# A two-layer kernel on one core: a small load moved, layer one's side work re-ordered, and the last unit cut into halves

**Profile.** The page is one execution under the profiler, slowest core; times in us unless marked ns, Lnnn a source line. Parts: engine busy times, 40 slices in busy tenths (PEclk is TensorE's granted clock), DMA queues, the critical chain, the costliest instruction groups (busy, mean ns, idle before and its releaser), DMA issues.

```text
span 996.0 us, 11869 instructions
## 1 busy us (share of the span) xinstructions
PE 987.8 (99%) x4390; PEld 822.4 (83%) x4390; DVE 750.8 (75%) x778; ACT 734.0 (74%) x1015; POOL 171.5 (17%) x180
## 2 busy tenths in 40 slices
PE   8999999999999999999999999999999999999998
PEld 7988888888888888888888888888888888888886
DVE  5877678578677766845668798888888878878786
ACT  6876867767767767676777787787787778678764
POOL 3413144233233310001101101201110110110000
PEclk9999999999999999999999999999999999999999
DMA  8533333324344140053430011110200201100112
GB/s 201 124 70 74 85 95 97 113 67 117 121 112 101 71 115 1 1 206 130 166 120 14 1 43 22 21 43 4 40 11 34 43 0 40 31 13 1 22 22 40
DMA packets 158568, 65.45 MB, mean 66 GB/s; under 512 B 138860, under 2 KB 148014, under 8 KB 158510
## 3 DMA queue, kind: packets, MB, share of 16 engines
q1 hardware_dynamic: 152734, 48.27, 20.2%
q0 software_dynamic: 3616, 15.73, 4.1%
q10 hardware_dynamic: 2160, 0.70, 0.3%
HBM read 40.70 MB, written 23.99 MB: 65 GB/s over the span
## 4 chain that ended last, share of the span: by engine, by line
PE 98%; DVE 1%; DMA 0%; ACT 0%; issue 0%; POOL 0%; POOLq 0%; DVEq 0%
PE S L1189 51%; PE U L1176 42%; PE U L1141 4%; DMA extra<-in_lower_bound_dram 0%; PE S L1229 0%; PE U L1107 0%; DVE H L932 0%; PE S L1099 0%; DVE G L937 0%; DVE V L804 0%; ACT extra L619 0%; ACT extra L624 0%; DVE keep L1092 0%; ACT extra L547 0%; DVE keep L959 0%
## 5 line engine op out<-in xcount | busy, mean ns | idle before, releaser
L1189 PE MATMUL S<-G,W_down 128*128 128x512 f32 (+2 forms) x2280 | 560.2, 387 | 0.0
L1189 PEld LDWEIGHTS S<-G,W_down 128*128 128x128 f32 x2280 | 427.9, 188 | 85.4
L1176 PE MATMUL U<-VF,W_up 128*128 128x512 f32 (+1 forms) x1848 | 459.9, 388 | 0.1
L1176 PEld LDWEIGHTS U<-VF,W_up 128*128 128x128 f32 x1848 | 346.4, 188 | 71.6 <-DVE H L919 0.9
L602 ACT ACTIVATE keep<-U 128x512 f32<-128x512 f32 (+1 forms) x352 | 208.9, 594 | 215.6 <-PE U L1176 215.5
L937 DVE TENSOR_TENSOR G<-H,G 128x1024 fp32r<-128x1024 f32 (+3 forms) x208 | 238.4, 1147 | 97.1 <-ACT G L651 96.6
L651 ACT ACTIVATE G<-H 128x1024 fp32r<-128x1024 f32 (+3 forms) x208 | 200.4, 986 | 4.5 <-DVE H L932 2.0
L932 DVE SCALAR_TENSOR_TENSOR H<-H,extra 128x1024 f32<-128x1024 f32 (+1 forms) x96 | 116.4, 1213 | 45.2 <-ACT extra L629 40.1
L919 DVE TENSOR_TENSOR H<-U,keep 128x1024 f32<-128x1024 f32 (+1 forms) x88 | 107.2, 1219 | 49.5 <-ACT keep L602 48.8
L911 DVE TENSOR_TENSOR H<-U,keep 128x1024 f32<-128x1024 f32 (+1 forms) x88 | 106.8, 1213 | 36.3 <-PE U L1176 35.9
L613 ACT ACTIVATE H<-H 128x1024 f32<-128x1024 f32 x80 | 84.4, 1055 | 0.0
(11 more groups left out here) (91 smaller groups left out, 398.4 us busy)
## 6 DMA issues: line engine op xcount, KB each, us to landing
ready_up<-G POOLq DMA_DIRECT2D x8, 896.0 KB, 3.9
W_up<-ready_up SPq DMA_DIRECT2D x8, 896.0 KB, 6.4
extra<-in_f_logit_dram SPq DMA_DIRECT2D x44, 128.0 KB, 3.2
extra<-in_x_dram SPq DMA_DIRECT2D x44, 128.0 KB, 3.2
middle<-sent SPq DMA_DIRECT2D x22, 256.0 KB, 3.4
V<-middle SPq DMA_DIRECT2D x5, 1024.0 KB, 4.9
out_dram<-extra SPq DMA_DIRECT2D x40, 128.0 KB, 2.7
ready_down<-G POOLq DMA_DIRECT2D x8, 512.0 KB, 2.9
```

Of the source, the lines that this page charges most:

```text
L1176: mm = nc.tensor.matmul(U[:, bank, 0:w], w_form(j, wp, a), v_form(stage, vp, b), start=fresh and i == 0, stop=i == 2, skip_group_check=True)
L1189: return nc.tensor.matmul(S[:, 2 * d + h, 0:w], W_down[:, j, wp, at], g_of(u, e, gp)[:, h * w:(h + 1) * w], start=j == 0 and e == 0 and k ...
```

**Starting point.**

| | before |
|---|---|
| median of 3 runs | 996.93 us (996.49 to 997.83) |
| the profiled execution: its own time, its span | 997.88 us, 996.0 us |
| TensorE (PE) busy | 987.8 us, 99% |
| VectorE (DVE) busy | 750.8 us, 75% |
| ScalarE (ACT) busy | 734.0 us, 74% |
| GpSimd (POOL) busy | 171.5 us, 17% |
| chain that ended last | PE 98%, DVE 1% |
| granted TensorE clock | 0.999 |
| named waits of PE: for the identity matrix, for `lower_bound` | 1.5 us, 1.5 us |
| named waits of PE: L1107, L1259, L1099 | 0.5 us, 0.3 us, 0.2 us |

**Reference program.**

```python
sig = 1.0 / (1.0 + np.exp(-f_logit))
f = lower_bound + (1.0 - lower_bound) * sig
i = 1.0 - f
for t in range(S):
    h = f[:, t] * h + i[:, t] * x[:, t]
    y[:, t] = h
# layer one
h = y @ w_in                      # 256 -> 2048
g = np.maximum(0.01 * h, h)
y = g @ w_out                     # 2048 -> 256
# layer two, other weights
h = y @ w_in
g = np.where(h >= 1, h, np.where(h <= -1, 0.0, (h + 1) ** 2 / 4))
out = g @ w_out
```

**Modification.**

- `lower_bound` is loaded by SyncE's queue as its first transfer, no longer by GpSimd's after the identity matrix.
- The low part of the first input weights (`w_plain(0, LO)`) is made by GpSimd, no longer by VectorE.
- In layer one ScalarE makes the high parts of the two "double" blocks of the stage ahead in units j = 3 and 4 instead of 4 and 5; VectorE makes their low parts in 4 and 5 instead of 5 and 6, and does the first half of each scan right after `drive` (end of units 2 and 5), the second at the start of units 3 and 6. `sum_early` stays at the start of VectorE's unit 4, and `transpose_f` at the end of unit 3.
- GpSimd's preparation of layer two's weights is paced by units 3, 8, 11, 16, 19, 24, 27, 32 instead of 3, 6, 9, ..., 24.
- In unit 16, products 1 and 2 change places.
- The last unit is worked on by halves of its 960 tokens by ScalarE and VectorE, and TensorE's last output products follow the halves.

```diff
-W2_FIRST, W2_STEP = 3, 3
+W2_UNITS = (3, 8, 11, 16, 19, 24, 27, 32)
...
+            sp.dma_start(rows[:, :], lower_bound.rearrange("(k p) -> k p", p=P)).then_inc(s_rows, 16)
             load_first(sp, f_logit, stage_f, 0, slice(0, 2), s_f0[0])
             load_first(sp, f_logit, stage_f, 1, slice(0, GROUPS), s_f0[1])
             sp.wait_ge(s_x0[0], 16)
...
-            pool.dma_start(rows[:, :], lower_bound.rearrange("(k p) -> k p", p=P)).then_inc(s_rows, 16)
 
             pool.wait_ge(s_raw_in[0], 16)
             nc.gpsimd.tensor_copy(w_plain(0, HI), raw[0][:, 0:4 * P]).then_inc(s_w_first_high, 1)
+            pool.wait_ge(s_w_first_high, 1)
+            nc.gpsimd.tensor_tensor(w_plain(0, LO), raw[0][:, 0:4 * P], w_plain(0, HI).bitcast(f32), ALU.subtract
+                                    ).then_inc(s_w_up, 1)
             pool.wait_ge(s_v0, KH)
...
-                pool.wait_ge(s_product, len(PRODUCTS) * (W2_FIRST + W2_STEP * pair + step))
+                pool.wait_ge(s_product, len(PRODUCTS) * (W2_UNITS[pair] + step))
...
-                if j in (4, 5):
-                    (double_high if ahead < STAGES1 else double2_high)(ahead, j - 4)
+                if ahead < STAGES1 and j in (3, 4):
+                    double_high(ahead, j - 3)
+                if ahead == STAGES1 and j in (4, 5):
+                    double2_high(ahead, j - 4)
...
+            def end_ramp(h):
+                act.wait_ge(s_sum, 2 * (END - PLAIN) + end_part(0, h))
+                if h == 0:
+                    act.wait_ge(s_bent, chunk(END - 1 - SECOND, 0))
+                nc.scalar.activation(part_of(square_of(END, 0), h), part_of(h_of(END, 0), h), ACT.Relu,
+                                     bias=half[:, 0:1], scale=0.5).then_inc(s_ramp, 1)
+
+            def end_square(h):
+                act.wait_ge(s_ramp, END - SECOND + h + 1)
+                nc.scalar.activation(part_of(square_of(END, 0), h), part_of(square_of(END, 0), h), ACT.Square
+                                     ).then_inc(s_square, 1)
+
+            def end_bend(h):
+                act.wait_ge(s_clip, END - SECOND + h + 1)
+                nc.scalar.activation(part_of(square_of(END, 1), h), part_of(square_of(END, 1), h), ACT.Square,
+                                     bias=half[:, 0:1], scale=0.5).then_inc(s_square, 1)
+
+            def end_high(e, h):
+                act.wait_ge(s_bent, 2 * (END - SECOND) + end_part(e, h))
+                q = 2 * (END - LAG) + e
+                act.wait_ge(s_down, chunk_end(LAG + (q - G_RING2) // 2, (q - G_RING2) % 2))
+                nc.scalar.activation(part_of(g_of(END, e, HI), h), part_of(h_of(END, e), h), ACT.Copy
+                                     ).then_inc(s_g_high, 1)
+
+            keep_product(END, BANK_A, KEEP_M1, 1)
+            bend(END - 1)
+            keep_product(END, BANK_D, KEEP_M5, 3)
+            g_high(END - 1, 0)
+            g_high(END - 1, 1)
+            keep_product(END, BANK_A, KEEP_U2, 4)
+            end_ramp(0)
+            end_square(0)
+            act.wait_ge(s_sum, 2 * (END - PLAIN) + end_part(1, 0))
+            keep_product(END, BANK_A, KEEP_U3, 7)
+            end_bend(0)
+            end_high(0, 0)
+            end_ramp(1)
+            end_high(1, 0)
+            end_square(1)
+            end_bend(1)
+            end_high(0, 1)
+            end_high(1, 1)
...
-                dve.wait_ge(*((s_w_high, 2 * pair) if pair else (s_w_first_high, 1)))
+                dve.wait_ge(s_w_high, 2 * pair)
...
-            weights_low(0)
             plain_low(0, 0)
             plain_low(0, 1)
+            dve.wait_ge(s_w_up, 1)
             weights_low(1)
...
-                if inputs and j == 3:
-                    scan(ahead, 0)
+                if inputs and j in (3, 6):
+                    scan_half(ahead, j // 3 - 1, 1)
+                    scan_carry(ahead, j // 3 - 1)
                 if inputs and j == 4:
                     sum_early(ahead)
-                if inputs and j == 6:
-                    scan(ahead, 1)
                 if u > PLAIN:
                     g_low(u - 1, 1)
                 add_second_chunk(u)
                 if u in (PLAIN, PLAIN + 2):
                     weight_sums_low(6 + (u - PLAIN) // 2)
-                if inputs and j == 5:
-                    double_low(ahead, 0)
-                if inputs and j == 6:
-                    double_low(ahead, 1)
+                if inputs and j in (4, 5):
+                    double_low(ahead, j - 4)
                 if j == 7:
                     single_low(ahead, 0)
...
                     transpose_x(ahead, j // 4)
                 if inputs and j in (2, 5):
                     drive(ahead, j // 4)
+                    scan_half(ahead, j // 4, 0)
...
+            def end_add(e, h):
+                dve.wait_ge(s_g, chunk(END - 1, e))
+                dve.wait_ge(s_product, len(PRODUCTS) * (END - PLAIN) + (6 if e == 0 else 7))
+                dve.wait_ge(s_kept, 4 * (END - PLAIN) + (4 if (e, h) == (1, 1) else 3))
+                bank = ((BANK_D, BANK_B), (BANK_A, BANK_C))[e][h]
+                kept = ((KEEP_U2, KEEP_M1), (KEEP_M5, KEEP_U3))[e][h]
+                nc.vector.tensor_tensor(part_of(h_of(END, e), h), U[:, bank, 0:last_w], keep[:, kept, 0:last_w], ALU.add
+                                        ).then_inc(s_sum, 1)
+
+            def end_clip(h):
+                dve.wait_ge(s_sum, 2 * (END - PLAIN) + end_part(1, h))
+                dve.wait_ge(s_bent, chunk(END - 1 - SECOND, 1))
+                nc.vector.tensor_scalar(part_of(square_of(END, 1), h), part_of(h_of(END, 1), h), -1.0, 1.0,
+                                        ALU.max, ALU.min).then_inc(s_clip, 1)
+
+            def end_quadratic(e, h):
+                at = part_of(h_of(END, e), h)
+                dve.wait_ge(s_square, 2 * (END - SECOND) + end_part(e, h))
+                nc.vector.scalar_tensor_tensor(out=at, in0=at, scalar=1.0, in1=part_of(square_of(END, e), h),
+                                               op0=ALU.max, op1=ALU.min if e == 0 else ALU.mult).then_inc(s_bent, 1)
+
+            def end_low(e, h):
+                dve.wait_ge(s_g_high, 2 * END + end_part(e, h))
+                nc.vector.tensor_tensor(part_of(g_of(END, e, LO), h), part_of(h_of(END, e), h),
+                                        part_of(g_of(END, e, HI), h).bitcast(f32), ALU.subtract).then_inc(s_g, 1)
...
+            end_add(0, 0)
+            g_low(END - 1, 1)
+            end_add(1, 0)
+            end_clip(0)
+            end_quadratic(0, 0)
+            end_add(0, 1)
+            end_quadratic(1, 0)
+            end_low(0, 0)
+            end_add(1, 1)
+            end_clip(1)
+            end_low(1, 0)
+            end_quadratic(0, 1)
+            end_quadratic(1, 1)
+            end_low(0, 1)
+            end_low(1, 1)
...
+                def add_part(u, e, h, ds):
+                    if u < END:
+                        pe.wait_ge(s_g_high, chunk(u, e))
+                    else:
+                        pe.wait_ge(s_g_high, 2 * END + end_part(e, h))
+                    for d in ds:
+                        one(u, e, d, h, 0)
+                        one(u, e, d, h, 1)
+                    if u < END:
+                        pe.wait_ge(s_g, chunk(u, e))
+                    else:
+                        pe.wait_ge(s_g, 2 * END + end_part(e, h))
+                    for d in ds:
+                        mm = one(u, e, d, h, 2, stop=(u, e) == (END, 1))
+                        if (u, e) == (END, 1):
+                            mm.then_inc(s_finished, 1)
+
+                for u, e in chunks:
+                    add_part(u, e, 0, range(KH))
+                add_part(END - 1, 1, 1, range(KH))
+                for d in range(KH):
+                    add_part(END, 0, 1, (d,))
+                    add_part(END, 1, 1, (d,))
...
+                    pe.wait_ge(s_leaky, chunk(u - 1, 0))
+                    product(u, 2)
                     pe.wait_ge(s_leaky, chunk(u - 1, 1))
-                product(u, 1)
-                product(u, 2)
+                    product(u, 1)
+                else:
+                    product(u, 1)
+                    product(u, 2)
...
-            down(UNITS - 2, 1)
-            down_last(UNITS - 1)
+            down_end()
```

More of the change, by code:

```diff
@@ L134, in build @@
         ROWS = last_w // 4
+        END = UNITS - 1
+        END_PARTS = ((0, 0), (1, 0), (0, 1), (1, 1))
         last_cols = keep[:, 0:KH]
@@ L205, in build @@
         s_out_last = sem("s_out_last")
+        s_finished = sem("s_finished")
         s_copied = sem("s_copied")
@@ L244, in g_of, with part_of, end_part @@
             return G[:, slot, part, 0:n]
+        def part_of(ap, h):
+            return ap[:, h * last_w:(h + 1) * last_w]
+        def end_part(e, h):
+            return END_PARTS.index((e, h)) + 1
         def by_halves(ap):
@@ L745, in _ @@
                     single_high(ahead, 4)
-            for u in range(SECOND, UNITS + 2):
```

(79 more changed lines are left out.)

**Forecast.** TensorE, fed without a gap at about 10.2 us a unit, was taken to set the time. 996.93 + 5.2 (holes) - 1.05 (start) - 0.5 (end) = 1000.6 us; predicted 1000.5, range 998.6 to 1002.0 us.

**After the run.** The kernel needs nearly the same time, 0.37% more.

The changed kernel takes 1000.73 us (median of 6 runs, 1000.48 to 1001.43); the kernel before, run beside it, 996.90 us (996.49 to 997.90). The ratio is 1.0037, 95% interval 1.0024 to 1.0050: slower by 3.8 us. The profiled execution took 1000.51 us, with a span of 998.7 us; the one of before had a span of 996.0 us.

A forecast was written before the change was run, and what follows sets the result against it.

The forecast's parts named there:

- The hole's place and number: Layer one, unit 28 and its like: one TensorE hole in each of the four stages 2 to 5, behind ScalarE's late copy.
- The hole's size: Late copy of the first product in layer one: 1.2 us plus 0.1 for the next copy, four times, +5.2 us.
- The other side: Layer one: relieved VectorE or a copy TensorE absorbs makes the holes vanish; 995.4 us; chance of within 0.2%: 0.14.
- The start: Kernel start: 1.51 us wait for `lower_bound` goes, first gate load is pushed back 0.45; net -1.05 us.
- The GpSimd low part: Kernel start, low part of the first input weights made by GpSimd: off the path.
- The end: Last unit: the halves close the 0.45 us hole before the last twenty products, stores keep their length; -0.5 us.
- The pace: GpSimd's preparation of the second weights: its slower pace touches no wait of TensorE, 0 us.

**Why the prediction was right, and where it was only nearly so.**

The change made the kernel slower, 1000.73 us for 996.90 us, and the main cause is one pair of operations in the wrong order across two queues. In layer one ScalarE was told to make a high part at the end of unit j = 3 that needs a sum (`sum_early`) which VectorE has in its queue only behind two transposes, as its first operation of unit 4. ScalarE stood idle for 3.08 us, and its copy of the next product out of PSUM, which TensorE needs before it may go on, came late. That lengthened a unit from 10.20 to 11.37 us in four stages, 4.7 us in all. With the high parts back in their old units and all the rest of the change the kernel took 996.03 us. With the sum moved ahead of the transposes into a gap of VectorE, and the high parts left early, it took 995.97 us. So the early high parts are harmless; their wait for the sum was the cost.

- **The hole's place and number.** It was said that a hole opens in the unit after j = 3 in four stages of layer one. The trace shows exactly four, each with the copy as its releaser. Right.
- **The hole's size.** It was put at 1.2 us for the first copy and 0.1 for the next, 5.2 us in all. The unit grew by 1.17 us, 4.7 us in all. The first term was too large because it was taken from the weight load, which wanted to start at 215.76 in the kernel before, 0.22 us ahead of its product at 215.98; the product was put off by 0.98 us. (The working had a slip as well: 215.75 + 0.5 + 0.60 is 216.85 and not 216.95; in the changed kernel 1.15 us passed from the sum's end at 215.31 to the copy's end at 216.46.) The second was 0.21, twice what was said.
- **That the size follows the sum.** With the sum 0.65 us earlier, between the transposes, TensorE's first wait fell from 0.81 to 0.22 us, the second stayed, and the kernel took 998.55 us, 2.5 us above the kernel with no hole.
- **The other side.** It was said that a relieved VectorE or an absorbing TensorE might let the holes vanish. VectorE was waiting for ScalarE in front of its last low part anyway (0.72 us idle), so half a scan less ahead of that changed nothing. With whole scans (and the old order of the two products of unit 16) the four holes were the same, 11.36 to 11.51 us a unit.
- **The start.** It was put at -1.05 us: a wait of 1.51 us for `lower_bound` less 0.45 for a later first gate load. The ten products of unit 0 did start 1.01 us earlier (11.30 for 12.31), but not by that sum, and the agreement is luck. The first gate transposes were not late (3.83 for 3.93; 3.50 to 4.51 over the kernels with the moved load, so 0.45 can't be seen). VectorE's second scan started 1.91 us earlier with the moved load, part of it as the first scan no longer ran beside a GpSimd cast (1.09 us for 1.43), and GpSimd's subtraction then took 0.90 us of that back. Nor does the lead last: with the low part of the first weights back on VectorE and the sum repaired the ten products started at 9.91, and stage 1 began at 48.30 us, no earlier than in a kernel with the old start that had them at 12.01 (48.27). TensorE had reached unit 1 before its weights, which landed at 10.71 us and were split by 12.83. The moved load alone gave 996.46 us beside 997.28, ratio 0.9994 (0.9986 to 1.0003). How much of the term stays is not resolved.
- **The GpSimd low part** was called off the path. It was on it for the start of unit 0: GpSimd's subtraction of 1.27 us made VectorE's scan beside it take 1.99 us for 1.09. That depends on which of the two starts first: in seven profiled kernels with this subtraction on GpSimd the scan was held up behind it in four (1.99 to 2.19 us), and in the others it was the subtraction that took longer (1.92 to 2.03). No cost shows in the total: with the low part back on VectorE the ratio to the kernel before was 1.0038, where the change had 1.0037.
- **The end.** Put at -0.5 us; by the traces -0.42 (11.14 for 11.56 us from the last input product to the last output product). With the halves alone the times do not resolve it: 997.16 us beside 997.28.
- **The pace** of GpSimd's work on the second weights was put at 0, and this step was wrong. With the old pace and all else of the change the kernel took 1003.10 us. GpSimd's subtraction of 128x896 then meets VectorE's low part of a double, which takes 2.56 us for 0.68, TensorE waits 1.23 us for the sum behind it, and unit 28 takes 12.75 us instead of 11.37. The sum of the prediction held since the new pace keeps the two apart, which the prediction had not seen to be needed.

The sum came out 0.1 us from the measured time, closer than its terms deserve: the holes were 0.5 us too large, and the rest of the change, put at -1.55, is -0.9 us by the time with all holes gone (996.0) against 996.90, so that the two errors offset. Against the 997.85 of the same session it is -1.8, ratio 0.9985 (0.9976 to 0.9994), so the times do not say whether -1.55 was too much. Nor is it shown that this gain comes from the two ends: alone, the new start gave a ratio of 0.9996 (0.9987 to 1.0005) and the new end 1.0001 (0.9993 to 1.0010). The new pace is a rival that no run isolates. With the old pace, the doubles at their old place and only the load moved, the same collision appeared in unit 22 of the slowest of eleven executions (11.87 us for 10.20), so a pace that avoids it may have a share; this stays open.

The best kernel measured has the change, the sum in the gap and the low part on VectorE: 995.60 us (993.96 to 997.18), ratio 0.9981 (0.9972 to 0.9989). Its lead over the sum in the gap alone (995.97, ratio 0.9983) is within the spread.

**What to carry to other kernels.**

When work is moved earlier in one engine's queue, look up what it waits for and where that stands in the other engine's queue, and then what stands behind it in its own: a harmless wait on an idle engine becomes a hole in the bound engine as soon as a copy out of PSUM is queued behind it. Move the producer with the consumer, into a gap that the trace shows. A faster start is worth only as much as the next arrival allows (here the first products came up to 2.5 us earlier and the next stage no earlier than in some kernels without it), so follow the lead to a later mark before it is counted. And where two engines hold one another up in some pairs of operations, the pace that keeps them apart is part of the design, even when no wait in the trace names it.

**What the runs showed of the hardware that was not expected.**

GpSimd and VectorE exclude one another in some pairs of operations. When VectorE's subtraction of 128x512, with both inputs in SBUF, started 0.1 us behind GpSimd's of 128x896, it took 2.56 us for its usual 0.68, and ended 0.55 us after GpSimd's end, while GpSimd's took 2.12 to 2.13, no longer than otherwise (2.14); this was seen three times, alike, in three kernels. A VectorE sum of two SBUF blocks that started late in the same GpSimd subtraction (211.43, with GpSimd's end at 212.18) ended 0.56 us after it. What was lost is thus set by GpSimd's end. VectorE's sums that read one input from PSUM are not held up: in the kernel before, one of 1.23 us ran from 220.99 beside the same GpSimd subtraction (220.31, 2.14 us). The one that starts first wins. In the changed kernel GpSimd started at 8.42 and the scan at 8.65 took 1.99; with GpSimd's later work at its old pace the scan happened to start first, took 1.09, and the GpSimd subtraction beside it took 2.03 for 1.27:

```profile
9.20 1.09 DVE L855 TENSOR_TENSOR_SCAN V<-extra,V 128x448 f32<-128x448 f32 x1
...
9.35 2.03 POOL L447 TENSOR_TENSOR W_up<-keep,W_up 128x512 fp32r<-128x512 f32 x1
```

The Trainium skill, on its page "SBUF — State Buffer", section "Who interferes with whom", states that a VectorE instruction with two SBUF inputs contends with a GpSimd instruction that reads SBUF, that one with at most one SBUF input and outside the 2-port performance modes does not, and that the order of issue decides which of the two blocks. The traces agree in all three points, with the numbers above.
